# Decay chain with doubled log r and uncentred decays, turns scaled by ScalarE, fold products spread, step tables per engine

**Trace summary.** How to read it: one execution, slowest core, us unless ns; L and a number is a source line. 1 busy time by engine, 2 the same in 40 slices (tenths; PEclk the granted TensorE clock), 3 DMA queues, 4 the chain that set the end, 5 groups by cost and what they waited for, 6 DMA issues and landing times.

```text
span 930.5 us, 14826 instructions
## 1 busy us (share of the span) xinstructions
PE 880.1 (95%) x5721; PEld 809.7 (87%) x5721; DVE 496.5 (53%) x797; ACT 431.7 (46%) x653; POOL 71.6 (8%) x64
## 2 busy tenths in 40 slices
PE   6976988899999999999999999999999999999996
PEld 3656988899998989998989999998888888888886
DVE  5787797597687687786786443732121211111111
ACT  6756755746755755755664333732121222222211
POOL 1000000000000000000000000002122121312221
PEclk9997999999999999999999999999999999999998
DMA  9678334343344343343332316110020202010001
GB/s 349 196 216 291 62 105 119 86 110 112 88 112 119 91 115 114 84 121 111 88 112 67 89 43 236 45 50 11 1 68 1 68 1 69 1 49 19 7 28 36
DMA packets 65754, 85.86 MB, mean 92 GB/s; under 512 B 8209, under 2 KB 51857, under 8 KB 65681
## 3 DMA queue, kind: packets, MB, share of 16 engines
q1 hardware_dynamic: 65680, 84.87, 30.4%
HBM read 45.22 MB, written 11.01 MB: 60 GB/s over the span
## 4 chain that ended last, share of the span: by engine, by line
PE 58%; DVE 13%; ACT 12%; issue 9%; SPq 6%; DMA 2%; DVEq 0%; ACTq 0%
PE hb L954 11%; PE hb L813 9%; PE acc L833 9%; PE acc L976 8%; PE bQ L954 5%; PE bR L954 5%; PE acc L907 3%; DVE g_sb L1269 3%; SPq L348 3%; PE bP L976 3%; ACT t_sb L1058 2%; DVE x_sb L1159 2%; DVE gL L1222 2%; PE hb L907 1%; PE bR L863 1%
## 5 line engine op out<-in xcount | busy, mean ns | idle before, releaser
L813 PE MATMUL hb<-xHL,winH 128*128 128x384 f32 x768 | 163.3, 348 | 9.1 <-DMA xHL<-yHL 8.8
L813 PEld LDWEIGHTS hb<-xHL,winH 128*128 128x128 f32 x768 | 134.4, 192 | 11.8 <-DMA xHL<-yHL 9.6
L1048 ACT CAST gH<-g_sb 128x384 fp32r<-128x384 f32 x128 | 65.8, 514 | 157.2 <-DVE g_sb L1269 157.2
L833 PE MATMUL acc<-gH,woutH 128*128 128x384 f32 x384 | 129.7, 338 | 8.8 <-DVE gL L1222 3.9
L1360 POOL TENSOR_TENSOR pL<-p_sb,pH 128x512 fp32r<-128x512 f32 x48 | 67.0, 1395 | 847.4 <-ACT pH L1109 847.4
L833 PE MATMUL acc<-gH,woutL 128*128 128x384 f32 x384 | 129.1, 336 | 0.0
L833 PE MATMUL acc<-gL,woutH 128*128 128x384 f32 x384 | 128.9, 336 | 0.0
L1269 DVE SCALAR_TENSOR_TENSOR g_sb<-t_sb,hb 128x384 f32<-128x384 f32 x128 | 71.0, 554 | 97.8 <-ACT t_sb L1058 92.1
L1058 ACT ACTIVATE t_sb<-hb,cst 128x384 f32<-128x384 f32 x128 | 74.1, 579 | 63.6 <-PE hb L813 63.3
L813 PE MATMUL hb<-xHL,winL 128*128 128x384 f32 x384 | 88.4, 338 | 0.0
L833 PEld LDWEIGHTS acc<-gH,woutH 128*128 128x128 f32 x384 | 72.3, 188 | 11.3 <-issue 8.1
(11 more groups left out here) (152 smaller groups left out, 1593.0 us busy)
## 6 DMA issues: line engine op xcount, KB each, us to landing
F<-QKc SPq DMA_DIRECT2D x48, 146.2 KB, 3.1
F<-QKs SPq DMA_DIRECT2D x48, 146.2 KB, 3.1
xHL<-yHL SPq DMA_DIRECT2D x48, 144.0 KB, 2.7
QKs<-in_qk_x_dram SPq DMA_DIRECT2D x8, 768.0 KB, 5.7
AR<-in_a_re_x_dram SPq DMA_DIRECT2D x8, 576.0 KB, 3.9
AI<-in_a_im_x_dram SPq DMA_DIRECT2D x8, 576.0 KB, 5.2
v_sb<-in_v_dram SPq DMA_DIRECT2D x24, 192.0 KB, 2.6
x_dram<-x_sb SPq DMA_DIRECT2D x24, 192.0 KB, 2.1
```

Of the source, the lines that this page charges most:

```text
L813: mm = pe.matmul(o, w[:, kk * DF1 + ft * P:kk * DF1 + (ft + 1) * P], xv(u)[:, 2 * kk + part, :], start=(i == 0), stop=(i == 8))
L833: mm = pe.matmul(acc[m][:, 0:UNIT], w[:, ft * DM + m * P:ft * DM + (m + 1) * P], gg[:, (n % 3) * UNIT:(n % 3 + 1) * UNIT], start=(ft == 0 ...
L1048: act.copy(gH[:, (n % 3) * UNIT:(n % 3 + 1) * UNIT], g_sb[:, :]).then_inc(s["hswish_high"], 1)
```

**Starting point.**

| what | before |
|---|---|
| median of 3 runs | 930.41 us (930.38 to 932.6) |
| profiled execution, its own time | 932.32 us |
| its span in the profile | 930.5 us |
| TensorE matmul busy | 880.1 us (95%) |
| VectorE busy | 496.5 us (53%) |
| ScalarE busy | 431.7 us (46%) |
| GpSimd busy | 71.6 us (8%) |
| mean granted TensorE clock | 0.984 |

**Task.**

```python
# attention, per token t
mag = np.sqrt(a_re * a_re + a_im * a_im)
scale = np.minimum(mag, 0.999) / (mag + 1e-06)
new_re = ar * S_re - ai * S_im          # ar, ai: a_re, a_im times scale
new_im = ar * S_im + ai * S_re
S_re, S_im = (new_re + kv, new_im)      # kv = k (outer) v
y[:, :, t] = q . S_re
# first MLP
h = x @ w_in
g = h * np.clip(h + 3.0, 0.0, 6.0) / 6.0
x2 = g @ w_out
# second MLP
out = (((x2 @ w1) * (x2 @ w2)) @ w3) @ w_out2
```

**Patch.** In the decay chain log r is held doubled: the cap and the subtraction become one VectorE instruction, ScalarE squares 1 + 1e-6/mag before its Ln, and the later Exp has a scale of 0.5 or -0.5. The decays are no longer centred on the middle of a chunk, so the subtraction of the middle, the small Exp of it and its use in the fold column go. The angle is held in whole turns: ScalarE multiplies it by 1/pi after Arctan, and the rounding takes one VectorE instruction in place of two. The steps get one table for ScalarE and one for VectorE and SyncE. Of the 64 fold products 40 stay at the start and 24 are given other slots among the chunks. Half of the `store_x` transfers of chunks 0 and 2 are issued by ScalarE, `scatter_last` of unit 0 stands ahead of the store of chunk 0, and the loads and splits of the weight pieces and some attention stages get other slots.

```diff
...
 FD = 10
-QUARTER_TURN = float(np.float32(np.pi / 4))
...
 TWO_PI = 6.283185
-LN_CAP = float(np.log(0.999))
-MIN_CHUNK_LOGR = -40.0
+LN_CAP2 = float(2 * np.log(0.999))
+MIN_CHUNK_LOGR2 = -80.0
...
-        ORDER_W = (0, 1, 4, 2, 5, 6, 3, 7)
-        HIGH_W = dict(zip(((-1, 7), (-1, 8), (-1, 9), (0, 0), (0, 1), (0, 2), (0, 4), (0, 8)), ORDER_W))
-        LOW_W = dict(zip(((-1, 7), (-1, 8), (-1, 9), (0, 2), (0, 3), (0, 4), (0, 5), (0, 9)), ORDER_W))
+        ORDER_W = (0, 1, 4, 2, 5, 6, 7, 3)
+        HIGH_W = dict(zip(((-1, 6), (-1, 8), (-1, 9), (-1, 10), (0, 1), (0, 2), (0, 4), (0, 8)), ORDER_W))
+        LOW_W = dict(zip(((-1, 6), (-1, 9), (-1, 15), (0, 2), (0, 3), (0, 4), (0, 5), (0, 9)), ORDER_W))
...
-        CHAIN = {-1: (None, 0, 0, 0, 1, 2, 3, 4, 5, 6, 8, 9, 16, 17),
-                 0: (3, 4, 5, 6, 7, 8, 9, 10, 11, 12, 13, 14, 15, 15),
-                 1: (0, 1, 2, 3, 4, 5, 6, 7, 8, 9, 10, 11, 12, 13)}
-
-        def steps(u, sl):
+        CHAIN_ACT = {-1: (None, 0, 1, 1, 4, None, 4, None, 7, None, 8, 9, None, None),
+                     0: (3, 4, 5, 6, 7, None, 9, None, 12, None, 12, 14, None, None),
+                     1: (0, 1, 2, 3, 4, None, 6, None, 9, None, 10, 13, None, None)}
+        CHAIN_DVE = {-1: (None, 0, None, 2, 3, 3, 4, 4, 7, 8, 8, 8, 16, 17),
+                     0: (None, 5, None, 6, 7, 8, 9, 10, 12, 12, 12, 12, 14, 16),
+                     1: (None, 1, None, 3, 4, 6, 6, 7, 8, 9, 10, 11, 13, 14)}
+
+        def steps(u, sl, chain):
...
                 return []
-            late = [(u + 1, t) for t, at_ in enumerate(CHAIN.get(u - 1, ())) if at_ == FT1 + sl]
-            return late + [(u + 2, t) for t, at_ in enumerate(CHAIN[min(u, 1)]) if at_ == sl]
+            late = [(u + 1, t) for t, at_ in enumerate(chain[min(u - 1, 1)]) if at_ == FT1 + sl] if u >= 0 else []
+            return late + [(u + 2, t) for t, at_ in enumerate(chain[min(u, 1)]) if at_ == sl]
...
-        W3_MM = {-2: {5: 40, 12: 2}, -1: {0: 7, 1: 7, 2: 4, 3: 4}}
-        W3_COPY = {(-2, 12): (0, 1, 2, 3, 4), (-1, 1): (5,), (-1, 2): (6,), (-1, 3): (7,)}
+        W3_MM = {-2: {5: 40}, -1: {0: 7, 1: 1, 3: 1, 4: 2, 5: 3, 6: 4, 8: 6}}
+        W3_COPY = {(-2, 12): (0, 1, 2, 3, 4), (-1, 3): (5,), (-1, 7): (6,), (-1, 8): (7,)}
         assert sum(sum(n.values()) for n in W3_MM.values()) == FT2 * FT2
...
-        STAGE = {-1: ((0, 3, 6), (1, 4, 7), (2, 5, 8)), 0: ((3, 7, 11), (4, 8, 12), (6, 10, 13))}
+        STAGE = {-1: ((0, 3, 6), (1, 4, 7), (2, 5, 8)), 0: ((2, 8, 11), (4, 9, 12), (6, 10, 13))}
...
                 return None
-            at_ = STAGE.get(u, ((1, 5, 9), (2, 6, 10), (4, 8, 12)))[("TK", "S", "YU").index(stage)]
+            at_ = STAGE.get(u, ((1, 5, 9), (3, 6, 11), (4, 8, 12)))[("TK", "S", "YU").index(stage)]
             return CPU * (u + 1) + at_.index(sl) if sl in at_ else None
...
             return FT1 * u + sl if u >= 0 else None
+
+        X_ON_ACT = {0: (3, 6), 2: (3, 6)}
+
+        def store_x(eng, g, first, end):
+
+            u, j = divmod(g, CPU)
+            eng.wait_ge(s["y_low"], g + 1)
+            y = yHL[:, :].bitcast(F32).rearrange("p (b n) -> p b n", n=P)
+            x = xv(u).bitcast(F32)[:, :, j * P:(j + 1) * P]
+            moves = ((x[0:D, 0:6, :], y[0:D, 0:6, :]),
+                     (x[D:D2, 0:6, :], y[YM:YM + D, 0:6, :]),
+                     (x[D2:P, 0:2, :], y[0:P - D2, 6:8, :]),
+                     (x[D2:P, 2:4, :], y[YM:YM + P - D2, 6:8, :]),
+                     (x[D2:D2 + 16, 4:6, :], y[P - D2:D, 6:8, :]),
+                     (x[D2 + 16:P, 4:6, :], y[YM + P - D2:YM + D, 6:8, :]))
+            for dst, src in moves[first:end]:
+                eng.dma_start(dst, src).then_inc(s[f"x_dma{u % 2}"], 16)
...
-            def store_x(g):
-
-                u, j = divmod(g, CPU)
-                if g == CPU:
-                    for i in range(W3_SLOTS):
-                        sp.wait_ge(s[f"w3_row_stored{i}"], 16 * len(range(i, FT2, W3_SLOTS)))
-                sp.wait_ge(s["y_low"], g + 1)
-                y = yHL[:, :].bitcast(F32).rearrange("p (b n) -> p b n", n=P)
-                x = xv(u).bitcast(F32)[:, :, j * P:(j + 1) * P]
-                done = s[f"x_dma{u % 2}"]
-                sp.dma_start(x[0:D, 0:6, :], y[0:D, 0:6, :]).then_inc(done, 16)
-                sp.dma_start(x[D:D2, 0:6, :], y[YM:YM + D, 0:6, :]).then_inc(done, 16)
-                sp.dma_start(x[D2:P, 0:2, :], y[0:P - D2, 6:8, :]).then_inc(done, 16)
-                sp.dma_start(x[D2:P, 2:4, :], y[YM:YM + P - D2, 6:8, :]).then_inc(done, 16)
-                sp.dma_start(x[D2:D2 + 16, 4:6, :], y[P - D2:D, 6:8, :]).then_inc(done, 16)
-                sp.dma_start(x[D2 + 16:P, 4:6, :], y[YM + P - D2:YM + D, 6:8, :]).then_inc(done, 16)
-
             load_a(0)
...
                 for sl in range(FT1):
-                    if (u, sl) == (-1, 5):
-                        for i in range(len(w3_banks), FT2):
-                            store_w3(i)
                     if (g := chunk(u, sl, "YU")) is not None:
-                        store_x(g)
-                        if g % CPU == 0:
+                        if g == 0:
+                            scatter_last(0)
+                            for i in range(len(w3_banks)):
+                                store_w3(i)
+                        if g == CPU:
+                            for i in range(W3_SLOTS):
+                                sp.wait_ge(s[f"w3_row_stored{i}"], 16 * len(range(i, FT2, W3_SLOTS)))
+                        store_x(sp, g, 0, X_ON_ACT.get(g, (6, 6))[0])
+                        if g > 0 and g % CPU == 0:
                             scatter_last(g // CPU)
...
                             load_v(g + 2)
-                        if g == 1:
-                            load_w(4)
+                        if g == 0:
+                            load_w(2)
+                            load_w(3)
                         if g == 2:
-                            for i in range(5, PIECES):
+                            for i in range(len(w3_banks), FT2):
+                                store_w3(i)
+                            for i in range(4, PIECES):
                                 load_w(i)
...
                             load_last(g // CPU + 1)
-                    for p, t in steps(u, sl):
+                    for p, t in steps(u, sl, CHAIN_DVE):
                         if t == 11 and p + 1 < NU:
...
                                     scatter_pair(sp, p, c, i)
-                            if p == 0:
-                                for i in range(len(w3_banks)):
-                                    store_w3(i)
-                                for i in (2, 3):
-                                    load_w(i)
                     if sl == 2 and u >= 1:
...
                         act.activation(W1[:, :], AR[:, :], ACT.Square).then_inc(s["squares"], 1)
+                if t == 1:
+                    act.activation(W3[:, :], AR[:, :], ACT.Abs).then_inc(s["abs_re"], 1)
                 if t == 2:
...
                     act.activation(W1[:, :], W1[:, :], ACT.Ln).then_inc(s["ln_mag"], 1)
-                    act.activation(W2[:, :], AR[:, :], ACT.Abs).then_inc(s["abs_re"], 1)
                     act.wait_ge(s["ln_mag"], p + 1)
-                    act.activation(W3[:, :], W1[:, :], ACT.Exp, scale=0.5).then_inc(s["exp_ln_mag"], 1)
+                    act.activation(W2[:, :], W1[:, :], ACT.Exp, scale=0.5).then_inc(s["exp_ln_mag"], 1)
                 if t == 3:
...
                     act.wait_ge(s["exp_ln_mag"], 2 * p + 2)
-                    act.activation(W4[:, :], W4[:, :], ACT.Ln, scale=1e-6, bias=ONE_C).then_inc(s["ln_one_more"], 1)
+                    act.activation(W4[:, :], W4[:, :], ACT.Square, scale=1e-6, bias=ONE_C).then_inc(s["one_more_squared"], 1)
+                    act.wait_ge(s["one_more_squared"], p + 1)
+                    act.activation(W4[:, :], W4[:, :], ACT.Ln).then_inc(s["ln_one_more"], 1)
                 if t == 4:
...
                     act.wait_ge(s["atan_arg"], p + 1)
-                    act.activation(W2[:, :], W2[:, :], ACT.Arctan, scale=-1 / QUARTER_TURN).then_inc(s["atan_done"], 1)
+                    act.activation(W2[:, :], W2[:, :], ACT.Arctan, scale=-4.0).then_inc(s["atan_done"], 1)
+                    act.wait_ge(s["atan_done"], p + 1)
+                    act.mul(W2[:, :], W2[:, :], float(1 / np.pi)).then_inc(s["turns_scaled"], 1)
                     act.preload_act_table_set("natural_log_exp_and_others")
-                if t == 9:
-                    act.wait_ge(s["log_r_centred"], p + 1)
-                    act.activation(mid_decay[:, :], blocks(W1)[:, :, P // 2 - 1], ACT.Exp).then_inc(s["mid_decays"], 1)
-                    act.activation(AI[:, :], AR[:, :], ACT.Exp).then_inc(s["q_decays"], 1)
-                    act.activation(AR[:, :], AR[:, :], ACT.Exp, scale=-1.0).then_inc(s["k_decays"], 1)
+                if t == 8:
```

(56 more changed lines are left out.)

**Effect.** Run time went down by 0.99%.

| | before | after |
|---|---|---|
| median | 930.39 us (4 runs, 929.97 to 932.6) | 921.35 us (4 runs, 919.53 to 923.06) |
| ratio after to before, 95% interval | | 0.9901 (0.9882 to 0.9921) |
| profiled execution, its own time | 932.32 us | 919.53 us |
| its span | 930.5 us | 917.7 us |
| mean granted TensorE clock in it | 0.984 | 0.989 |

The kernel is 9.0 us faster by the medians. The two profiled executions differ by 12.8 us, since the one of before is slow and the one of after fast for its kernel.

What follows compares the result with a forecast made beforehand. The prediction took TensorE to bound the kernel, and summed 930.4 - 5 (prologue) - 1 (clock) - 2 (steady units) = 922.4 us, with a range of 914 to 929 us.

Steps and rivals of the forecast that it cites:

- TensorE bounds the kernel: Whole kernel: TensorE is busy 880.1 of 930.5 us, its work stays, so only idle time and low clock can be won.
- The prologue: Path through the chunks to the first gemm1: moving eight fold products (5.3 us), the scatter and stores was to win 5 us.
- its clock: TensorE's granted clock, low mostly before 200 us, may stay up: worth 1 us.
- The steady units: Steady state: of about 2 us TensorE idle time per 50 us, 2 us were to be won over all units.
- VectorE's lost work: Steady state: VectorE loses the centring (1.35 us) and two passes like the cap's 0.75 us, 2.9 us per unit.
- ScalarE gains two passes: Steady state: ScalarE gets two more passes, estimated near 2.2 us together.
- The way to the other side: ScalarE's extra passes and DMA issues delay seven units 1 to 2 us each, prologue wins only 3: about 936 us; slower 0.06.

**Why the prediction was right in its total and wrong in its terms.**

The main cause of the measured outcome is that the new arithmetic and the new schedule, its step tables above all, work only together. The arithmetic takes 2.6 us a unit from VectorE, the tables keep the long passes that remain out of the slots in which y, g and the state are handed over. With the arithmetic alone (its Exps at their old step) the kernel took 931.9 us, with the schedule alone 932.3 us, both slightly slower than before (930.4 us), and with both 921.4 us. The same shows in units 2 to 5 of the first MLP, each taken from ScalarE's first pass over `hb` to that of the next: 272.5 us before, 274.7 with the arithmetic alone, 270.1 with the schedule alone, 264.9 with both.

With the one old table put back under everything else it took 936.9 us, 15.6 us more than the change. That is not the tables' share of the win. Putting back the whole old schedule cost less, 10.5 us, since the change's attention slots, fold products and stores cost 5 us beside the old table. It shows that these other parts need the new tables.

- TensorE bounds the kernel and only its idle time and its clock can be won: right. Its instructions are the same, the last 424 us of the two traces are alike within 0.2 us, and the win lies wholly ahead of them. Of the 7.6 us of units 2 to 5, 6.0 us are idle time of TensorE.
- The prologue, all that lies ahead of the first MLP slice, was to give 5 us and its clock 1 us: wrong in size. TensorE began the first MLP slice 4.7 us earlier (77.6 us against 82.3), but the first ScalarE pass behind it came 2.3 us later, and the second unit (unit 1) started 1.0 us earlier. The prediction asked what releases the first slice and not what releases the next. The change issues the load of the first w_out piece at 80.3 us (72.7 before), behind the stores of the last three folded rows, whose products it had moved later (76.2 to 80.2 us). ScalarE's in-order stream waits for that load ahead of the first hidden activations. The chain of waits after:

```profile
80.26 4.85 DMA woutL_raw<-in_moe_w_out_dram
85.13 1.47 ACT woutH L418
86.60 1.37 ACT winH L418
87.97 0.49 ACT t_sb L1065
```

  That holds TensorE for 8.1 us, and the clock falls in it: it was at 1.2 GHz from 86.0 to 92.8 us. In itself the new prologue is worth something: with the old one under the rest of the change the kernel took 923.3 us, 1.9 us more, with intervals that overlap, and unit 1 started 3.6 us later.
- The steady units were to give 2 us, of about 2 us of idle time per 50 us: this is the term that was mis-sized. Units 2 to 5 gave 7.6 us, and units 1 to 5 12.0 us in the profiled executions. The size of VectorE's lost work was right (2.9 us a unit forecast, 2.6 us measured). The idle time to be had was read from a single window that has 1.9 us idle, and then most of it was taken as fixed. In units 2 to 5 TensorE idled 8.7 us before and 2.7 us after; of what is left, units 3 and 5 have about 1 us left each, units 2 and 4 0.3 us.
- The step tables and moved slots got no term at all, though they make up most of the diff's steady part. This is the step that failed: work was counted by engine and not by what stands ahead of each hand-over. An example is the low part of g, which before stands behind four products (3.5 us) on VectorE. TensorE waited 1.4 us for it in units 2 and 4, the same with the new arithmetic alone, and at most 0.3 us with the new tables.
- ScalarE gains two passes near 2.2 us a unit together: right, 18.1 us over 8 units is 2.3 us a unit. The Trainium skill ("ScalarE: Activation LUTs", What ACT_TABLE_LOAD costs) gives an ACTIVATE with immediate scale and bias 186 ns and 0.833 ns a column, by which a pass of 1152 columns would take 1.15 us, an estimate; the trace agrees with 1.15 to 1.17 us.
- The way to the other side was that ScalarE's added passes delay what follows by 1 to 2 us in each of seven units, until the kernel takes about 936 us. It was a real mechanism, which the change avoids by its tables: with the two Exps ahead of the copy of y, TensorE waited 2.5 us for it and the kernel took 940.6 us, 8.7 us more than with the Exps behind it. With one table under the rest of the change it took 936.9 us, but that this meets the forecast 936 is luck. Units 2 to 5 were there less than 1 us each longer than before (3.4 us together), not 1 to 2, and unit 1 started 0.9 us later than before, not 3 us earlier.
- The total, 922.4 us forecast and 921.35 us measured, came out because errors cancel: by the profiled executions the prologue and its clock were overrated by 5 us (6 us against 1.0), and the steady units were underrated by some 8 us (7.6 us in units 2 to 5 and, without the clock, some 2.7 us in unit 1, against 2 us). What is left over is the clock in unit 1, up to 1.7 us, and that the two profiled executions differ by 12.8 us but the medians by 9.0. Such an agreement says little for the sum behind it.

Not shown: what each single entry of the two tables is worth, and whether two tables are needed. Only the old table was put back; one table with other slots, such as the products in slot 13, was not tried. The reading that the products' move out of slot 12 frees SyncE and, through the x2 stores, ScalarE, is a chain in the traces. It was not tried by moving that one step alone. That the late load of w_out takes back the earlier start of the first slice is read from such a chain too; no run issued that load earlier with all else kept.

**What to carry to other kernels.**

When several engines interleave stages by slot, price a change by what it puts ahead of each hand-over in the in-order streams, and not by busy time: here 2.6 us less work a unit was worth nothing in one schedule (931.9 us against 930.4) and 11 us in another (921.4 us against 932.3). A step table that several engines share ties a pass on one engine to a slot that only suits the other, so a table for each engine is worth trying when work moves between them. After forecasting an earlier start of a bound engine, follow the next two waits as well.

**What the runs showed of the hardware that was not expected.**

The granted clock of TensorE matters in the middle of a busy stretch too. Before, it was 0.93 in 150 to 200 us: at the 1.2 GHz level from 157.6 to 161.0 us and from 171.2 to 174.6 us, each time within 0.6 us of the end of a wait of 2.7 us. After, with those waits at 0.9 and 1.1 us, it was at 2.4 GHz for the whole window. The two stretches cost up to 3.4 us, half of their length, beside the idle time itself. But after has such a stretch too, from 120.1 to 123.5 us, at the end of a wait of 2.5 us, so the profiled difference holds some 1.7 us of it. Such a wait does not always bring a fall: in the change with one old step table TensorE waited 2.7 us up to 324.5 us, and the clock stayed at 2.4 GHz.

A table load of ScalarE took 1.28 us, at each of the four loads a unit. The pass ahead ended 0.02 us before it and, where the data were there (three of the four), the next pass started 0.01 us behind it: in one case the load ran from 275.11 to 276.39 us and the next pass began at 276.41 us.
